# One batch per round, with attention and folded gate weights computed by head in plain fp32 on 64x32 and 128x32 array pieces

## The diff under test

A round is now one batch, with 24 slots; there are eight rounds. `pp` is kept unsplit and by head, `[64 rows of a head, 4 pairs, 32]`, and a build is one step per chunk of 512 folded columns instead of four: eight plain fp32 matmuls, each on an array piece of 64 rows by 32 columns, with the raw weights moving (512 columns), even heads into one bank and odd heads into the other. The first and second scores are made in the same way, with k and q moving (288 columns), and copied to SBUF by ScalarE; the second scores are then turned back by transposes (`back`). The packing product has 128 x 32 pieces with v moving (64 columns); its division by the row sums is done on its result, which one more transpose (`pack_T`) brings into the form of `pp`. The weight splits (`cut_w`, `cut_pp`) are gone, the gate weights are loaded once for each batch instead of once for two, and the head holds one batch's attention, one build and four of the twelve splits of `w_out`; the other eight are in the first round's slots.

```diff
@@ -23,19 +23,19 @@
 SCALE = 1.0 / float(D) ** 0.5
 EPS = 1e-9
 
-PAIRS = B // 2
 BC = 2 * P
 NB = DF // BC
 NJ = BC // P
-CHUNKS = 4
-SLOTS = NB * CHUNKS * NJ
-BUILDS = NB * NP
+HALVES = 2
+SLOTS = NB * HALVES * NJ
+PERCHUNK = HALVES * NJ
 AHEAD = 3
 FT = DF // P
-RAW = 3
 NBANK = 4
 YH = AHEAD + 2
 GROUPS = -(-KT // 2)
+NX3 = 4
+OVER = S - P
 
 NF = DF2 // P
 BLOCKS = TOK // BANK
     def head(self):
         put, stage = self.put, self.stage
         put("load_pk", 0)
         put("load_v", 0)
         put("load_q", 0)
...
+        self.load_w()
+        for n in range(NX3):
+            put("load_wo", n)
+        self.load_w()
+        stage("scores1", 0, 0), stage("scores1", 0, 1)
+        stage("soft1", 0, 0), stage("soft1", 0, 1)
         put("load_pk", 1)
...
+        stage("turn1", 0, 0), stage("recip1", 0, 0), stage("turn1", 0, 1), stage("recip1", 0, 1)
+        put("cut_wo", 0)
+        stage("pack", 0)
         put("load_v", 1)
...
+        put("cut_wo", 1)
+        stage("pack_T", 0)
+        put("cut_wo", 2)
+        stage("scores2", 0, 0), stage("scores2", 0, 1)
         put("load_q", 1)
...
+        stage("back", 0, 0)
+        stage("exp2", 0, 0), stage("back", 0, 1)
         self.build()
...
+        stage("norm2", 0, 0), stage("exp2", 0, 1), stage("back", 0, 2)
+        stage("norm2", 0, 1), stage("exp2", 0, 2), stage("turn2", 0, 0)
+        stage("norm2", 0, 2), stage("turn2", 0, 1)
         put("cut_a", 0, 0)
...
+        stage("turn2", 0, 2)
+        put("cut_a", 0, 1)
+        put("cut_wo", 3)
 
     def plan(self, r):
 
         at = [[] for _ in range(SLOTS)]
...
+        x = r + 1
+        for c in range(NB):
+            at[PERCHUNK * c + 1].append(("build",))
+        if x < B:
+            for slot, name, g in ((0, "scores1", 0), (1, "scores1", 1), (2, "soft1", 0), (2, "soft1", 1),
+                                  (4, "turn1", 0), (4, "recip1", 0), (5, "turn1", 1), (5, "recip1", 1), (7, "pack", 0),
+                                  (9, "pack_T", 0), (11, "scores2", 0), (12, "scores2", 1), (14, "back", 0),
+                                  (15, "exp2", 0), (15, "back", 1), (16, "norm2", 0), (16, "exp2", 1), (16, "back", 2),
+                                  (17, "norm2", 1), (17, "exp2", 2), (18, "norm2", 2), (18, "turn2", 0),
+                                  (19, "turn2", 1), (20, "turn2", 2)):
+                at[slot].append((name, x, g))
+            if x + 1 < B:
+                at[2].append(("load_pk", x + 1))
+                at[8].append(("load_v", x + 1))
+                at[13].append(("load_q", x + 1))
+            at[20].append(("cut_a", x, 0))
+            at[22].append(("cut_a", x, 1))
...
+        k_in = attention_sb("k_in", [P, NP, S])
+        q_in = attention_sb("q_in", [P, NP, S])
+        v_in = attention_sb("v_in", [P, KT, DM])
+        at_out = attention_sb("at_out", [P, KA, S])
         ident = sb("ident", [P, P])
...
+        p_in = ring("p_in", 2, [P, NP, M])
+        pk = sb("pk", [P, P])
+        pp = ring("pp", 2, [P, NP, M])
+        w1 = ring("w1", 2, [P, S])
         stat1 = ring("stat1", 2, [P, 8])
...
+        wT = ring("wT", 2, [P, KT, P])
+        s2T = ring("s2T", 2, [P, S])
         a2 = ring("a2", 3, [P, 2 * H, M])
         stat2 = ring("stat2", 3, [P, 3, 2 * H])
...
+        w_raw = ring("w_raw", 2, [P, NP, 2, BC])
         woh, wol = sb("woh", [P, FT, DM], F32R), sb("wol", [P, FT, DM], F32R)
...
+        g_hi, g_lo = ring("g_hi", 2, [P, KA, BANK], F32R), ring("g_lo", 2, [P, KA, BANK], F32R)
+        a_hi = ring("a_hi", 2 * HALVES, [P, KA, HALF], F32R)
+        a_lo = ring("a_lo", 2 * HALVES, [P, KA, HALF], F32R)
         y = ring("y", 3, [P, HALF])
         yh, yl = ring("yh", YH, [P, HALF], F32R), ring("yl", YH, [P, HALF], F32R)
...
+        x3 = ring("x3_", NX3, [P, KM, HALF])
...
+        def tiles_of(g):
+
+            return (2 * g * P, (2 * g + 1) * P) if g < GROUPS - 1 else (OVER,)
...
                 if name == "scores1":
...
+                    x, h = args
+                    q.wait_ge(f"p_in{x % 2}", 16 * (x // 2 + 1))
+                    q.wait_ge(f"k_in{h}", 16 * (x + 1))
+                    ps = take(j), take(j + 1)
+                    for t in range(NP):
+                        for par in range(2):
+                            rows = slice(par * D, par * D + D)
+                            done = e.matmul(ps[par][t * M:(t + 1) * M, 0:HALF], p_in[x % 2][rows, t, :],
+                                            k_in[rows, t, h * HALF:(h + 1) * HALF], start=True, stop=True)
+                    done.then_inc(sems["s1"], 1)
                 elif name == "turn1":
...
+                    x, par = args
+                    q.wait_ge("exp1", 2 * x + par + 1)
+                    for part, tiles in enumerate(((0, P, 2 * P, 3 * P), (OVER,))):
                         ps = take(j + part)
...
+                        for n, at in enumerate(tiles):
+                            done = e.transpose(ps[:, n * P:(n + 1) * P], w1[par][:, at:at + P], ident[:, :])
                         done.then_inc(sems["turned1"], 1)
                 elif name == "pack":
...
+                    x, _ = args
                     ps = take(j)
...
+                    q.wait_ge("v_in", 32 * (x + 1))
+                    q.wait_ge("w_kept", 4 * x + 4)
+                    for par in range(2):
                         for kt in range(KT):
...
+                            for t in range(NP):
+                                head = 2 * t + par
+                                done = e.matmul(ps[t * M:(t + 1) * M, par * D:par * D + D],
+                                                wT[par][:, kt, t * M:(t + 1) * M], v_in[:, kt, head * D:head * D + D],
+                                                start=kt == 0, stop=kt == KT - 1)
                     done.then_inc(sems["pack"], 1)
+                elif name == "pack_T":
+                    x, _ = args
+                    ps = take(j)
+                    q.wait_ge("packed", 2 * x + 2)
+                    e.transpose(ps[:, 0:P], pk[:, :], ident[:, :]).then_inc(sems["pack_T"], 1)
                 elif name == "scores2":
...
+                    x, h = args
+                    ps = take(j), take(j + 1)
+                    q.wait_ge(f"q_in{h}", 16 * (x + 1))
+                    q.wait_ge("pp_ready", x + 1)
+                    for t in range(NP):
+                        for par in range(2):
+                            rows = slice(par * D, par * D + D)
+                            done = e.matmul(ps[par][t * M:(t + 1) * M, 0:HALF], pp[x % 2][rows, t, :],
+                                            q_in[rows, t, h * HALF:(h + 1) * HALF], start=True, stop=True)
+                    done.then_inc(sems["s2"], 1)
+                elif name == "back":
+                    x, g = args
                     ps = take(j)
...
+                    q.wait_ge("s2_kept", 4 * x + (2 if g == 0 else 4))
+                    for c, at in enumerate(tiles_of(g)):
+                        for par in range(2):
+                            to = (2 * c + par) * P
+                            done = e.transpose(ps[:, to:to + P], s2T[par][:, at:at + P], ident[:, :])
+                    done.then_inc(sems["back"], 1)
                 elif name == "turn2":
...
+                    x, g = args
+                    k, n = GROUPS * x + g, len(tiles_of(g))
                     ps = take(j)
                     q.wait_ge("a_ready", k + 1)
...
+                    a = a2[k % 3][:, :, :].rearrange("p h m -> p (h m)")
+                    for par in range(2):
                         for c in range(n):
...
+                            to, of = (par * n + c) * P, (2 * c + par) * P
+                            done = e.transpose(ps[:, to:to + P], a[:, of:of + P], ident[:, :])
                     done.then_inc(sems["turned2"], 1)
                 elif name == "build":
                     i, = args
...
+                    x = i // NB
+                    ps = take(j), take(j + 1)
+                    q.wait_ge("pp_ready", x + 1)
+                    q.wait_ge(f"w_raw{i % 2}", 32 * (i // 2 + 1))
+                    w = w_raw[i % 2][:, :, :, :].rearrange("p t w c -> p t (w c)")
+                    for t in range(NP):
+                        for par in range(2):
+                            rows = slice(par * D, par * D + D)
+                            done = e.matmul(ps[par][t * M:(t + 1) * M, :], pp[x % 2][rows, t, :], w[rows, t, :],
+                                            start=True, stop=True)
+                    done.then_inc(sems["built"], 1)
                 elif name == "hidden":
                     s, = args
...
+                    i, r, n, u = s // PERCHUNK, s // SLOTS, s // NJ % HALVES, s % NJ
+                    hi, lo, ah, al = g_hi[i % 2], g_lo[i % 2], a_hi[(2 * r + n) % 4], a_lo[(2 * r + n) % 4]
...
+                if name == "scores1":
+                    x, h = args
+                    q.wait_ge("s1", 2 * x + h + 1)
```

(163 more changed lines are left out.)

466 lines of the change are left out of this document (131 added, 335 removed).

## The computation

```python
def _attn_ref(q, k, v, p) -> np.ndarray:
    scale = 1.0 / np.sqrt(q.shape[-1])

    def sm_attn(qq, kk, vv):
        s = scale * np.matmul(qq, kk.transpose(0, 1, 3, 2))
        s = s - np.max(s, axis=-1, keepdims=True)
        a = np.exp(s)
        a = a / (np.sum(a, axis=-1, keepdims=True) + 1e-09)
        return np.matmul(a, vv)
    p_packed = sm_attn(p, k, v)          # p: 8 x 8 x 32 x 64
    out = sm_attn(q, p_packed, p_packed) # q, k, v: 8 x 8 x 576 x 64
    return out.astype(np.float32)

# x: 4608 x 512 (the heads side by side)
def _moe_ref(x, w_gate, w_val, w_out):   # 512 x 1536, 512 x 1536, 1536 x 512
    g = x @ w_gate
    silu = g * (1.0 / (1.0 + np.exp(-g)))
    val = x @ w_val
    return (silu * val @ w_out).astype(np.float32)

def _moe2_ref(x, w_in, w_out):           # 512 x 2048, 2048 x 512
    h = x @ w_in
    neg, pos = h <= -1.0, h >= 1.0
    g = np.where(pos, h, np.where(neg, 0.0, (h + 1.0) ** 2 / 4.0))
    return (g @ w_out).astype(np.float32)
```

## The kernel as it stood

| | before |
|---|---|
| median of 3 executions | 1668.51 us (1668.05 to 1670.6) |
| profiled execution, its own time | 1670.32 us |
| its span in the profile | 1668.5 us |
| TensorE (PE) busy | 1636.8 us, 98% |
| VectorE (DVE) busy | 815.4 us, 49% |
| ScalarE (ACT) busy | 697.0 us, 42% |
| GpSimd (POOL) busy | 545.9 us, 33% |
| mean granted TensorE clock | 0.989 |

### One profiled run, no edit

One profiled execution on the slowest core, in us unless ns is written; L12 is line 12 of the kernel. 1 busy time (PEld: TensorE's weight loads), 2 busy tenths in 40 slices (PEclk: granted clock), 3 DMA queues, 4 the chain that ended last, 5 costly groups with the idle time before them and its releaser, 6 DMA issues. The chain is left out here.

```text
span 1668.5 us, 24306 instructions
## 1 busy us (share of the span) xinstructions
PE 1636.8 (98%) x9312; PEld 1440.3 (86%) x9312; DVE 815.4 (49%) x1616; ACT 697.0 (42%) x1347; POOL 545.9 (33%) x510
## 2 busy tenths in 40 slices
PE   6899999999999999999989999999999999999998
PEld 5699999999999999999988888888888888888887
DVE  3566677666776667666655422323232323232322
ACT  2544345443454434544435443433343434343432
POOL 3433345333453334544325422222222222222221
PEclk9699999999999999999999999999999999999999
DMA  6343213232132211211053100101010101010000
GB/s 222 109 130 91 63 52 114 66 90 89 33 116 61 64 55 33 95 39 39 23 184 103 35 16 6 46 1 51 1 51 1 51 1 51 1 51 1 26 1 26
DMA packets 70260, 95.43 MB, mean 57 GB/s; under 512 B 9728, under 2 KB 42496, under 8 KB 70144
## 3 DMA queue, kind: packets, MB, share of 16 engines
q1 hardware_dynamic: 70144, 93.87, 17.7%
HBM read 74.97 MB, written 18.87 MB: 56 GB/s over the span
## 5 line engine op out<-in xcount | busy, mean ns | idle before, releaser
L978 POOL TENSOR_TENSOR g3l<-g,g3h 128x512 fp32r<-128x512 f32 x144 | 185.9, 1291 | 579.0 <-ACT g3h L914 579.0
L701 POOL TENSOR_TENSOR yl<-y,yh 128x288 fp32r<-128x288 f32 x192 | 155.1, 808 | 416.4 <-ACT yh L518 416.3
L329 PE MATMUL bank<-a_hi,g_hi 128*128 128x288 f32 x768 | 234.2, 305 | 3.3 <-DVE g_lo L615 3.3
L945 DVE TENSOR_SCALAR clip<-bank 128x512 f32<-128x512 f32 x144 | 99.1, 689 | 278.9 <-PE bank L857 278.9
L329 PE MATMUL bank<-a_lo,g_hi 128*128 128x288 f32 x768 | 227.6, 296 | 0.0
L329 PE MATMUL acc<-yh,woh 128*128 128x288 f32 x768 | 227.5, 296 | 0.0
L329 PE MATMUL bank<-a_hi,g_lo 128*128 128x288 f32 x768 | 227.2, 296 | 0.0
L329 PE MATMUL acc<-yh,wol 128*128 128x288 f32 x768 | 227.0, 296 | 0.0
L857 PE MATMUL acc<-wo3l,g3h 128*128 128x512 f32 x576 | 226.7, 394 | 0.0
L857 PE MATMUL acc<-wo3h,g3h 128*128 128x512 f32 x576 | 226.2, 393 | 0.0
L329 PE MATMUL acc<-yl,woh 128*128 128x288 f32 x768 | 226.2, 295 | 0.0
(11 more groups left out here) (94 smaller groups left out, 3021.2 us busy)
## 6 DMA issues: line engine op xcount, KB each, us to landing
w_raw<-w_gate SPq DMA_DIRECT2D x96, 128.0 KB, 2.1
w_raw<-w_val SPq DMA_DIRECT2D x96, 128.0 KB, 2.2
k_in<-kT SPq DMA_DIRECT2D x16, 576.0 KB, 4.8
q_in<-qT SPq DMA_DIRECT2D x8, 1152.0 KB, 6.5
x_scratch<-x SPq DMA_DIRECT2D x16, 576.0 KB, 3.4
out<-o_sb SPq DMA_DIRECT2D x36, 256.0 KB, 2.1
v_in<-v_rows SPq DMA_DIRECT2D x8, 1024.0 KB, 5.7
x_raw<-x_scratch SPq DMA_DIRECT2D x8, 1024.0 KB, 5.5
```

The source lines that it names most:

```text
L329: done = e.matmul(out, a, b, start=first and c == 0, stop=last and c == n - 1)
L701: e.tensor_tensor(yl[s % YH][:, :], y[s % 3][:, :], yh[s % YH][:, :].bitcast(F32), ALU.subtract).then_inc(sems["yl"], 1)
L945: e.tensor_scalar(clip[h % 2][:, :], bank[h % NBANK][:, :], -1.0, 1.0, ALU.max, ALU.min).then_inc(sems["clip"], 1)
L978: e.tensor_tensor(gl[h % GH][:, :], g[h % 2][:, :], gh[h % GH][:, :].bitcast(F32), ALU.subtract).then_inc(sems["gl"], 1)
```

## Timing with the edit

The kernel now needs 4.6% less time.

| | before | after |
|---|---|---|
| median | 1669.55 us | 1593.23 us |
| ratio to before, 95% interval | | 0.9544 (0.9527 to 0.956) |
| span of the profiled execution | 1668.5 us | 1591.2 us |
| TensorE (PE) busy | 1636.8 us | 1546.2 us |
| VectorE, ScalarE, GpSimd busy | 815, 697, 546 us | 702, 604, 424 us |

A forecast was written before the change was run, and what follows sets the result against it. TensorE was taken to bound the kernel, busy 189.97 of 190.00 us in a steady round. Terms: -32 - 68 - 96 + 48 + 74 + 20 = -54 us, giving 1614 us, range 1585 to 1685.

The forecast's parts named there:

- The overlap of the pieces: In builds and attention, eight 64x32 pieces on different rows and columns share the array: about 1.0 us per build.
- The rival in the prediction: Pieces follow one another at 64-column spacing: about 3.7 us per build, 17 per attention batch, 1785 us; slower had 0.22.
- Builds: TensorE's time for builds: 96 before at about 0.7 us, 68 us; 48 after at about 1.0 us, 48 us.
- Attention: TensorE's attention behind the head: six batches at 16 us, 96 us, before; seven at 10.5 us, 74 us, after.
- The head: Stretch before the first gate product: one batch instead of two, shrinking from 77.3 to about 45 us, counted as -32.
- Waits: 20 us added because each build and score step now holds two of four banks.
- The doubled weight loads: Gate weights loaded for each batch instead of once for two; claimed to stay off the path.

## Afterwards

### Why the prediction was right, and where its terms were off

**The main cause.** TensorE now makes builds and attention with up to eight matmuls at a time on pieces of its array, and so spends less time on them. In the slots this saves 58 us (builds 17.5, attention 40.2), of which 22 us are given back in waits and slower neighbours. In the head, ahead of the first gate product, TensorE is busy for 15.0 us in place of 57.4, because each step is cheaper and because one batch stands there and not two; it is idle for about 20 us before and after, and the head is 41 us shorter.

**The overlap of the pieces: right, and it decides.** The prediction had no row on 64x32 pieces; it argued from scores on 64-column pieces whose records followed faster than one lasted, and took eight pieces to cost about 1.0 us. That argument did not carry it: the builds before, on the whole array and so without any pieces, had records of 0.40 us that started 0.24 us apart, so a record that outlasts the next start shows no pieces at work together. The overlap was an assumption that proved true. The eight take 1.09 us for 512 columns in the timeline, and cost 0.88 us where one set follows another. Eight extra matmuls per build on eight pieces took 0.88 us; the same eight on one piece took 7.03 us and made the kernel 1930 us; on four column pieces, twice, 1.76 us. Had the pieces not overlapped, the builds alone would have cost 48 x 6.15 = 295 us more than they do. The change lives on this one property. The Trainium skill ("TensorE: Matmul & The Clock Gate", the part on packing small matmuls) says that row and column tiles run concurrently, and gives 6.32x for nine 32x32 tiles. The runs here agree on the concurrency: 7.03 us against 0.88 us is 8.0x for eight 64x32 tiles in fp32, when one set follows another.

**The rival in the prediction** had the pieces follow one another at the spacing of the 64-column scores, 3.7 us per build, and the kernel at 1785 us. That was no price for pieces that do not overlap, which is 7.03 us: at the 0.43 us per record of 512 columns that one piece took, a record of 288 columns would take 0.24 us alone (an estimate), and the 64-column scores' records followed at 0.13 to 0.15, so they must have overlapped in part already.

**Plain fp32 as such: a loss.** With the kernel before and only its builds made plain fp32 on the whole array, 0.86 us each in place of 0.71, the kernel took 13.7 us more (ratio 1.0082). A whole-array fp32 matmul costs more than three fp32r matmuls; it pays only because the small operands leave room for seven others.

**Builds: 68 to 48 us expected.** In the slots they went from 65.3 to 47.8 us. Right, within 3 us; the prediction also counted the builds that stand in the head, which its term for the head already holds.

**Attention: 96 to 74 us expected, 88.7 to 48.5 measured.** This term was mis-sized by 18 us. The old price was 14.8 us per batch, not 16, and the new one 6.9, not 10.5. Per batch the packing product went from 5.4 to 1.3 us, the second scores from 4.1 to 1.3, the first scores from 2.3 to 1.4; the transposes, counted with the new ones that turn the scores back, stayed at 3.0 us. The prediction gave the new attention as one figure, without its parts; the packing product is the part that fell most. These parts are read from the traces, and no run took their cause apart, as two things changed at once. One is the pieces: one after another, at 0.43 us per 512 columns, the 80 packing records of 64 columns would take 4.3 us and the 32 records of the second scores 7.7 us (estimates), and each took 1.3. The other is which operand moves. Before, `v` and `q` were the weights, up to 128 columns of them, loaded anew for every 64 columns that moved; now the weights are 32 columns. A group of 20 packing records before, 2.76 us of matmuls, had loads of 2.85 us, where the 80 loads of a whole batch now take 1.16 us:

```profile
163.19 2.85 PEld L368 LDWEIGHTS bank<-wT,v_in 128*128 128x128 f32 x20
...
159.67 1.16 PEld L310 LDWEIGHTS bank<-v_in,wT 128*32 128x32 f32 x80 [0.17 <-issue]
```

**The head: 32 us shorter expected, 41.2 measured.** The first gate product starts at 36.1 us, not at about 45. With the second batch's attention put back into the head it starts at 56.3 us, and the kernel takes 1603.7 us: the batch costs 20 us in the head, where its steps wait for one another, and 10 us in the slots. The other 21 us are not tested apart, but the traces say where they lie: with two batches in the head in both cases, TensorE was busy for 57.4 us of it before and for 27.7 us then, and idle for 19.9 and 28.6 us. So TensorE's cheaper steps gave 30 us and more idle time took back 9. Whether the weight splits and the eight splits of `w_out` that left the head shortened it as well stays open. The prediction gave the head as one figure, without the prices of its steps. In much of the head they are about twice those in the slots, as for these 20 packing records of the kernel before, which took 2.76 us there:

```profile
16.99 5.07 PE L368 MATMUL bank<-wT,v_in 128*128 128x64 f32 x20 [0.41 <-issue]
```

**Waits: 20 us expected, 12.2 measured, and 9.6 of another kind.** That the two add up to 21.8 us, close to the 20, is luck: the second kind was not foreseen. Idle time rose by 12.2 us. Here the reason given was right: a build holds two of the four banks until it is rounded, with an attention step beside it few or none are left, and the next gate product waits for the rounding. In each of seven rounds there are three such waits, 0.87 and 0.79 us beside steps that take two banks and 0.43 us beside one that takes a single bank. The first of them:

```profile
134.28 0.40 PE L277 MATMUL bank<-a_hi,g_hi 128*128 128x288 f32 x1
134.52 0.30 PE L277 MATMUL bank<-a_lo,g_hi 128*128 128x288 f32 x1
134.65 0.29 PE L277 MATMUL bank<-a_hi,g_lo 128*128 128x288 f32 x1
...
135.84 0.29 PE L277 MATMUL bank<-a_hi,g_lo 128*128 128x288 f32 x1
136.07 1.09 PE L360 MATMUL bank<-w_raw,pp 64*32 64x512 f32 x16
137.05 0.72 PE L290 MATMUL bank<-k_in,p_in 64*32 64x288 f32 x16
138.64 0.40 PE L277 MATMUL bank<-a_hi,g_hi 128*128 128x288 f32 x1 [0.87 <-DVE g_lo L536]
```

With each build one slot later, where mostly no attention step stands, the 14.5 us of these waits left TensorE's idle time, some 4 us stayed as shorter waits between matmuls, and the kernel took 1584.1 us, another 0.6% less.

The other 9.6 us: the unchanged gate and projection products take longer. The same lines show where: the first fp32r matmul behind pieces starts 0.24 us ahead of the next (134.28 to 134.52), and the last one ahead of pieces 0.23 us ahead of them (135.84 to 136.07), where 0.13 is usual. Some 0.1 us is lost on each side of a stretch of pieces. Summed over all gate and projection matmuls in the slots, the spacing beyond 0.13 us at such borders and at those of the transposes is about 18 us after and 9 us before, which is nearly all of the 9.6 us.

The data type is not what costs ahead of the pieces. In the kernel before with plain fp32 builds on the whole array, the build starts 0.14 us behind the last fp32r matmul (274.56 to 274.70), at the usual spacing, while the 64-column score pieces of that same kernel start 0.22 us behind (103.10 to 103.32). On the other side the pieces are not alone: behind transposes on the whole array the first fp32r matmul also takes 0.22 us. The Trainium skill ("TensorEngine Tiling (Array Packing)", the key properties) says that a change of tiling mode drains TensorE. The 0.22 us ahead of pieces, against 0.13 to 0.14 ahead of the whole array, fit that; the loss behind whole-array transposes is not explained by it.

**Sum.** Head -41.2, builds -17.5, attention -40.2, idle +12.2, slower neighbours +9.6: -77.1 us, against -54 predicted. The direction was right, and so was the mechanism, although its deciding step was assumed; the size was short by the attention (18 us) and the head (9 us). The doubled weight loads (121 MB in place of 95) stayed off the path, as predicted: no wait of TensorE's matmuls in the slots names them.

### What to carry to other kernels

Where operands are small by nature (64 rows of a head, 32 of packed values), lay out each one at its own rows and send its output to its own partitions, and put the matmuls of different pieces next to each other: eight of them then cost what one costs here, which can outweigh plain fp32 against a split into three. Price such a change by the number of pieces in use at once, and by the borders: keep the pieces' stretches few and long. And when a step takes more PSUM banks at once than before, look which neighbour takes the rest in the same slot; one slot of distance was worth 9 us here. Idle time of the matmuls does not show every wait: compare the starts of neighbouring records as well. For the stretch ahead of the steady part, price each step at the pace measured there, which was half that of the slots here.

### What the runs showed of the hardware

- A plain fp32 matmul of 512 columns shows as two records and holds its piece for 0.88 us (eight in a row on one 64x32 piece took 7.03 us). On the whole array it costs 0.86 us, where three fp32r matmuls cost 0.71.
- Pieces with other columns, the same rows and other moving data overlap fully (four: 1.76 us for eight matmuls), and so do the row halves that write to another bank (0.88 us for eight).
- Between fp32r matmuls of the whole array, which start every 0.13 us, a stretch of 64x32 fp32 pieces costs about 0.1 us on either side (0.22 us ahead, 0.24 behind). Ahead of plain fp32 matmuls on the whole array nothing is lost (0.14 us); behind transposes on the whole array 0.09 us is.
- The first fp32r matmuls behind the head, from 36 to 39 us at a granted clock of 0.50 (the 1.2 GHz level), started every 0.24 us in place of 0.13, and so did those of the kernel before from 77.3 us on. With each build one slot later they started every 0.24 us as well, though the profile gives a granted clock of 1.00 from 36.3 to 39.3 us. At 5.9 us, too, a group of eight score pieces took 1.22 us, and in the slots 0.72, though the granted clock of the first 20 us is given as 1.00. So the clock in these profiles does not tell the pace of the first 40 us; the spacing of the matmuls does.
